# Attention and two expert layers on one core: q, k and v stored as the kernel reads them, no turning of q and k, and the attention units in a new order

## The chip, the cores and the metric

The kernel runs on one NeuronCore of a Trainium2 chip. The metric is the device time of one execution in microseconds (us). Engines are named as in the profile: PE (TensorE matmuls; PEld is its weight load), DVE (VectorE), ACT (ScalarE), POOL (GpSimd) and SP (SyncE, which here only issues transfers).

## What is computed

All in float32. Attention over 4 batches, 8 heads, 576 tokens, head size 64, in two forms that are added; then two mixture-of-experts layers over 2304 tokens, 512 channels, 8 experts, hidden size 1024.

```python
q_d, k_d, v_d = mean over groups of 4 tokens of q, k, v          # 144 pooled tokens
out_up    = repeat(softmax(q_d k_d^T / 8) v_d, 4)                # "pooled" part
out_local = softmax(where(|i - j| < 4, q k^T / 8, -1e9)) v       # "local" part, a band of 7 keys
x = (out_up + out_local) as (2304, 512)
x = moe(x, top-1 expert, with an output gate)
return moe2(x, top-1 expert)
```

The expert layers are the same in both kernels.

## The kernel before

The program has two stages. The first is the attention; the second, the routing and the two expert layers, is not touched.

**Units.** The attention is cut into 34 units. A *pooled* unit p`b``pair` (16 of them) does one batch and one pair of heads on the 144 pooled tokens. A *local* unit l`i` (18) does 128 tokens, all 8 heads, each half of 64 queries against its 70 keys. The class `Order` writes the units down by hand. Slot k of the main loop runs, on each engine in its own instruction stream, a step of up to five units:

- PE: `scores(k)`, then `turn_probs(k-2)` (transposes of the probabilities), `rows(k-4)` and later `gate_logits(k-4)` for local units, with `times_v(k-3)` between.
- DVE: `maxima(k)` (reads the scores from psum, adds the mask or subtracts the maximum), `add_pooled(k-3)` for a local unit, `sums(k)` (waits for the exponentials; row sums and reciprocals).
- POOL: `shift(k)` (subtracts the row maximum, local units only) and `normalise(k)`; in some slots also one of three additions `sum_v` of a batch's pooled v.
- ACT: `exps(k)` and the copies out of psum: `probs_out(k-2)`, `rows_out`, `pooled_out`, `logits_out`.

The scores have two sets of psum banks and the turned probabilities one, so PE can be about one unit ahead of DVE in the scores, and DVE takes the units strictly one after another.

**Turning q and k.** q and k lie in memory as (batch, head, token, 64). `load_raw` (SP) brings a tile of 128 tokens in pieces of 256 bytes into q_raw and k_raw (three buffers each). `turn_tile` (PE, L1041) transposes the 4 head pairs of each into the psum banks 4 and 5, which the turned probabilities use too; `tile_out` (ACT, L539 and L542) copies them to qT and kT; `pool_tile` (DVE, L730 and L734) sums groups of 4 tokens into q_pool and k_pool. There are 18 tiles: 0 to 4 ahead of slot 0, the others at the end of the slots that the names give (`l0:9` turns tile 9 at the end of the slot of l0):

```python
names = ("p00:5 p01:6 p02:7 p03:8 l0:9 l1:10 l2 p10:11 l3:12 p11 p12 p13:13 l4:14 l5:15 p20:16 l6:17 p21 l7 "
         "p22 l8 p23 l9 p30 l10 p31 l11 p32 l12 p33 l13 l14 l15 l16 l17").split()
```

**v.** `load_windows` brings the 70 rows of v for each half of a local unit (four buffers), `load_v4` the rows of a batch for the pooled v. v_win is zeroed by DVE first, since the windows at a batch's edge are filled in part.

**After the attention** PE, DVE and ACT wait for the last gate logits (`l_copy`); DVE L817 is the first instruction of the routing. The weights of the first expert are loaded by SP behind its last v window.

## Time and profile before

| | us |
|---|---|
| median of 3 runs | 819.39 (818.09 to 820.52) |
| the profiled execution's own time | 821.36 |
| its span, first to last instruction | 819.7 |
| PE busy (share of the span) | 759.1 (93%) |
| DVE busy | 496.1 (61%) |
| ACT busy | 353.5 (43%) |
| POOL busy | 196.5 (24%) |

The shares are means over two stages of different kinds. The attention takes the span up to 194.0 us, where L817 starts; the rest is the expert layers. A row of the timeline gives the start, the duration of the group, engine, line, operation and how many instructions it holds, in brackets the idle time before it.
### The profile page before, as it was taken

The page shows a single profiled execution, that of the slowest core. Times are in us where ns is not written, and L with a number is a line of the kernel's source. Part 1 is how long each engine was busy: PE and PEld are TensorE (multiplying, and loading weights), DVE is VectorE, ACT ScalarE, POOL GpSimd, SP SyncE. Part 2 cuts the span into 40 slices and gives each one's busy share as a digit, 9 for nine tenths or more (in the row PEclk, how much of TensorE's full clock was granted, in tenths as well). Part 3 has the DMA queues.
Part 4 walks back from the last instruction along what each step waited for, and adds up shares of the span by engine and source line. Part 5 has one row for each costly group of instructions (what it writes and reads, how often), then busy time and mean ns, then how long its engine had stood idle before and what let it go on. Part 6 is the DMA issues. An engine that isn't in the chain of part 4 may idle for free.

```text
span 819.7 us, 15862 instructions
## 1 busy us (share of the span) xinstructions
PE 759.1 (93%) x5011; PEld 625.6 (76%) x5012; DVE 496.1 (61%) x944; ACT 353.5 (43%) x466; POOL 196.5 (24%) x241
## 2 busy tenths in 40 slices
PE   4588988898999999999999988899999999999994
PEld 3477877787788877888777867778888888888883
DVE  6667666644985897888988866831435433455210
ACT  3345455444154463545552624013536534556321
POOL 1565465430111121112111100102211211221211
PEclk9978699876999999999999998989999999999997
DMA  9988632255691464445655430431444641662110
GB/s 171 192 171 191 136 83 82 70 174 214 222 361 48 151 233 154 141 141 170 227 179 205 136 133 27 142 117 40 151 141 153 220 146 61 209 207 80 38 38 17
DMA packets 101288, 118.18 MB, mean 144 GB/s; under 512 B 63231, under 2 KB 67839, under 8 KB 101120
## 3 DMA queue, kind: packets, MB, share of 16 engines
q1 hardware_dynamic: 90256, 88.22, 36.8%
q0 software_dynamic: 7200, 22.55, 8.0%
q10 hardware_dynamic: 3792, 6.87, 2.3%
q8 instruction: 26, 0.43, 0.2%
q14 instruction: 14, 0.11, 0.0%
HBM read 100.58 MB, written 18.09 MB: 145 GB/s over the span
## 4 chain that ended last, share of the span: by engine, by line
PE 63%; DVE 14%; issue 9%; ACT 3%; SPq 3%; DVEq 2%; POOL 2%; DMA 2%; ACTq 0%; POOLq 0%
PE psum L1232 15%; PE psum L1204 14%; PE psum L1210 8%; PE psum L1237 7%; PE psum L1219 3%; DVE w_lo L797 3%; DVE psum L955 2%; PE psum L1190 2%; PE psum L1124 2%; SPq L319 2%; PE psum L1085 2%; PE psum L1108 2%; PE psum L1041 2%; DVE l_now L955 1%; PE psum L1252 1%
## 5 line engine op out<-in xcount | busy, mean ns | idle before, releaser
L797 DVE TENSOR_TENSOR w_lo<-staged,w_hi 128x1024 f32 (+1 forms) x128 | 148.1, 1219 | 25.6 <-issue 21.8
L1232 PE MATMUL psum<-w_hi,hid_hi 128*128 128x512 f32 x352 | 141.7, 402 | 4.5 <-ACT hid_hi L656 2.9
L1204 PE MATMUL psum<-w_hi,x_hi 128*128 128x512 f32 x352 | 142.8, 406 | 1.6 <-ACT x_hi L635 1.6
L1204 PE MATMUL psum<-w_lo,x_hi 128*128 128x512 f32 x352 | 140.1, 398 | 0.0
L944 DVE TENSOR_TENSOR hid_lo<-psum,hid_hi 128x1024 fp32r<-128x1024 f32 x44 | 53.7, 1220 | 140.7 <-ACT hid_hi L656 140.7
L1232 PE MATMUL psum<-w_lo,hid_hi 128*128 128x512 f32 x352 | 137.9, 392 | 0.0
L606 ACT ACTIVATE w_hi<-staged 128x1024 f32 (+1 forms) x128 | 124.7, 1048 | 2.5 <-issue 2.5
L629 ACT ACTIVATE y_sb<-psum,gate_list 128x512 f32<-128x512 f32 x44 | 30.3, 689 | 203.0 <-PE psum L1237 200.0
L955 DVE CUSTOM_DVE_ANT_0 psum<-y_sb,wg 128x512 f32<-128x512 f32 x168 | 109.8, 724 | 0.0
L1210 PE MATMUL psum<-w_hi,x_lo 128*128 128x512 f32 x352 | 90.0, 397 | 3.4 <-DVE x_lo L938 3.4
L649 ACT ACTIVATE hid<-psum 128x1024 f32<-128x1024 f32 x44 | 45.1, 1026 | 101.2 <-PE psum L1210 101.2
L1237 PE MATMUL psum<-w_hi,hid_lo 128*128 128x512 f32 x352 | 87.1, 389 | 0.0
L1210 PEld LDWEIGHTS psum<-w_hi,x_lo 128*128 128x128 f32 x352 | 65.7, 188 | 21.4 <-DVE x_lo L938 6.0
L1232 PEld LDWEIGHTS psum<-w_hi,hid_hi 128*128 128x128 f32 x352 | 66.2, 188 | 18.7 <-issue 5.6
L1204 PEld LDWEIGHTS psum<-w_hi,x_hi 128*128 128x128 f32 x352 | 66.6, 189 | 15.4 <-DVE w_lo L797 2.0
L1204 PEld LDWEIGHTS psum<-w_lo,x_hi 128*128 128x128 f32 x352 | 66.6, 189 | 14.7
L1237 PEld LDWEIGHTS psum<-w_hi,hid_lo 128*128 128x128 f32 x352 | 66.1, 188 | 13.7
L1232 PEld LDWEIGHTS psum<-w_lo,hid_hi 128*128 128x128 f32 x352 | 66.2, 188 | 13.1
L938 DVE TENSOR_TENSOR x_lo<-psum,x_hi 128x512 fp32r<-128x512 f32 x44 | 30.2, 687 | 49.0 <-ACT x_hi L635 39.3
L505 POOL DMA_INDIRECT out<-y_sb,dst_now x22 | 22.6, 1026 | 116.0 <-ACT y_sb L629 111.5
L1219 PE MATMUL psum<-ident,hid 128*128 128x128 f32 x352 | 47.3, 279 | 0.0
L488 POOL DMA_INDIRECT x_in<-x_rows,src_now x19 | 23.3, 1227 | 98.5 <-PE psum L1190 98.5
(179 smaller groups left out, 997.0 us busy)
## 6 DMA issues: line engine op xcount, KB each, us to landing
staged<-in_moe_w SPq DMA_DIRECT2D x128, 512.0 KB, 5.5
y_rows<-y_sb POOLq DMA_DIRECT2D x22, 256.0 KB, 4.5
v<-in_v SPq DMA_DIRECT2D x8, 576.0 KB
x_rows<-x_out ACTq DMA_DIRECT2D x18, 256.0 KB, 3.5
q_raw<-in_q SPq DMA_DIRECT2D x16, 256.0 KB, 5.1
k_raw<-in_k SPq DMA_DIRECT2D x16, 256.0 KB, 5.2
v_win<-in_v SPq DMA_DIRECT2D x28, 140.0 KB
wg<-in_w_gate_t ACTq DMA_DIRECT2D x1, 2048.0 KB, 9.5
```

The lines of the kernel that those rows point to most:

```text
L606: a.activation(w_hi[:, bass.ds(slot + c * PIECE, PIECE)], staged[:, c * PIECE:(c + 1) * PIECE], ACT.Copy).then_inc(hi_done[half], 1)
L629: a.activation(y_sb[:, :], psum[:, 5, :], ACT.Copy, scale=gate_list[:, bass.ds(j, 1)]).then_inc(y_ev, 1)
L649: a.activation(hid[:, :].rearrange("p (c n) -> p c n", c=2), psum[:, 0:2, :], ACT.Relu).then_inc(h_ev, 1)
L797: w.tensor_tensor(w_lo[:, at], staged[:, c * PIECE:(c + 1) * PIECE], w_hi[:, at].bitcast(F32), ALU.subtract).then_inc(lo_done[half], 1)
L938: w.tensor_tensor(lo, psum[:, 4, :], hi.bitcast(F32), ALU.subtract).then_inc(x_inT_ev, 1)
L944: w.tensor_tensor(lo, psum[:, 2:4, :], hi.bitcast(F32), ALU.subtract).then_inc(hT_lo, 1)
L955: w.tensor_tensor_reduce(psum[:, 6 + e % 2, :], y_sb[:, :], wg2[:, e, :], 1.0, 0.0, ALU.mult, ALU.add, l_now[:, e:e + 1]).then_inc(l_step, 1)
L1204: m.matmul(psum[:, c, :], x_hi[:, i, :], wt[:, o:o + 512], start=(i == 0 and wt is w_hi), stop=False)
L1210: ins = m.matmul(psum[:, c, :], x_lo[:, i, :], w_hi[:, o:o + 512], start=False, stop=(i == KD - 1))
L1219: ins = m.transpose(psum[:, 2 + i // 4, (i % 4) * P:(i % 4 + 1) * P], hid[:, i * P:(i + 1) * P], ident[:, :])
L1232: m.matmul(psum[:, 5, :], hid_hi[:, i, :], wt[:, o:o + DM], start=(i == 0 and wt is w_hi), stop=False)
L1237: ins = m.matmul(psum[:, 5, :], hid_lo[:, i, :], w_hi[:, o:o + DM], start=False, stop=(i == KF - 1))
```

## The change

The program's inputs are laid out otherwise in memory, outside of the timed execution: q_cols and k_cols hold, for each pair of heads, 128 rows (2 heads x 64) by tokens, which is what qT and kT are; k_cols and v_rows have 3 rows of zeros at both ends of every batch (582 instead of 576); v_rows holds whole token rows of 512.

- `load_qk` brings kT and qT directly: batch 0 pair by pair (kT and qT of one pair, a semaphore each), later batches whole. q_raw, k_raw, `turn_tile`, `tile_out`, and the zeroing of v_win and of kT's edges are gone. qT now holds all tokens.
- `pool_tile` (18 times, 4 pairs of 128 tokens) becomes `pool_pair` (16 times, one pair of 576 tokens). Two come ahead of slot 0; then the pair of the pooled unit k+2 is summed at the end of slot k.
- The constant tables and the masks of DVE move from ahead of everything to slot 2 (`tables`), and PE's wait for the gate weights to the first `gate_logits`.
- The order of the units is new, and so are the slots of `sum_v`. The psum banks 4 and 5 serve the turned probabilities alone.

```diff
-        names = ("p00:5 p01:6 p02:7 p03:8 l0:9 l1:10 l2 p10:11 l3:12 p11 p12 p13:13 l4:14 l5:15 p20:16 l6:17 p21 l7 "
-                 "p22 l8 p23 l9 p30 l10 p31 l11 p32 l12 p33 l13 l14 l15 l16 l17").split()
-        self.first = [0, 1, 2, 3, 4]
...
+        names = ("p00 p01 p02 p03 l0 p10 l1 p11 l2 p12 l3 p13 l4 p20 l5 p21 l6 p22 l7 p23 l8 "
+                 "l9 p30 l10 p31 l11 p32 l12 p33 l13 l14 l15 l16 l17").split()
+        self.units = [("pooled", int(u[1]), int(u[2])) if u[0] == "p" else ("local", int(u[1:])) for u in names]
         self.n = len(self.units)
         self.slots = range(self.n + 4)
```

```diff
+            def load_qk(b, pairs, done):
+                for cols, dram, rows in ((kT, k_cols, SP_ROWS), (qT, q_cols, S)):
+                    sp.dma_start(cols[:, pairs, b * rows:(b + 1) * rows],
+                                 dram[:, pairs, b * rows:(b + 1) * rows]).then_inc(done, 16)
...
+            load_qk(0, slice(0, 1), qk_first[0])
+            load_qk(0, slice(1, 2), qk_first[1])
             load_v4(0)
-            for t in range(len(order.first), len(order.first) + RAW):
-                load_raw(t)
-            sp.wait_ge(zeroed, 1)
-            for i in range(WINDOWS):
-                load_windows(i)
+            load_qk(0, slice(2, 3), qk_first[2])
+            load_qk(0, slice(3, 4), qk_first[3])
+            load_windows(0)
+            load_windows(1)
+            load_qk(1, slice(0, HP), qk_in[1])
+            load_windows(2)
+            load_windows(3)
             for slot in order.slots:
-                for t in order.turned(slot):
...
                     b, f = order.v_steps[slot]
                     if f == FACTOR - 1 and b + 1 < B:
                         load_v4(b + 1)
+                        if b + 2 < B:
```

```diff
+            def tables():
+                w.memset(src_list[:, :], 0).then_inc(tok_table, 1)
+                w.memset(ends[:, 0:1], 0.0).then_inc(tok_table, 1)
+                dve.wait_ge(tok_table, 8)
...
+                first, last = slice(0, BAND), slice(KS - BAND, KS)
+                for kind, rows, cols in ((1, lower, first), (2, lower, last), (2, higher, first), (3, higher, last)):
+                    chain.link(w.memset(mask[rows, kind, cols], NEG))
+
+            def pool_pair(b, pair):
+
+                at = b % 2 * SD
+                dve.wait_ge(qk_first[pair] if b == 0 else qk_in[b], 32)
+                w.tensor_reduce(k_pool[:, pair, at:at + SD],
+                                kT[:, pair, b * SP_ROWS + BAND:b * SP_ROWS + BAND + S].rearrange("p (j f) -> p j f", f=FACTOR),
                                 X_AXIS, ALU.add).then_inc(pooled, 1)
-                dve.wait_ge(k_ev, t + 1)
-                w.tensor_reduce(k_pool[:, :, at:at + POOL_COLS],
-                                kT[:, :, BAND + t * P:BAND + (t + 1) * P].rearrange("p a (j f) -> p a j f", f=FACTOR),
+                w.tensor_reduce(q_pool[:, pair, at:at + SD],
...
+            pool_pair(0, 1)
             for k in order.slots:
+                if k == 2:
+                    tables()
                 if order.unit(k):
                     maxima(k)
                 if order.unit(k - 3, "local"):
                     add_pooled(k - 3)
                 if order.unit(k):
                     sums(k)
-                for t in order.turned(k):
-                    pool_tile(t)
```

**PE, early in the attention.** The names read written tile, operands, shape and count. In the kernel before, in the slots of p10, l3 and the start of p11's (L1041 turns q and k, L1055 and L1067 are pooled and local scores, L1085 and L1079 turn local and pooled probabilities, L1108 and L1098 are the products with v, L1118 rows, L1124 gate logits):

```order
L1085 MATMUL psum<-ident,prob2 70x128 x8
L1108 MATMUL psum<-turned0,v_win 64x64 x16
L1041 MATMUL psum<-ident,q_raw 128x128 x4
L1041 MATMUL psum<-ident,k_raw 128x128 x4
L1067 MATMUL psum<-kT,qT 64x70 x16
L1085 MATMUL psum<-ident,prob0 70x128 x8
L1118 MATMUL psum<-ident,xT0 128x128 x4
L1108 MATMUL psum<-turned1,v_win 64x64 x16
L1041 MATMUL psum<-ident,q_raw 128x128 x4
L1041 MATMUL psum<-ident,k_raw 128x128 x4
L1124 MATMUL psum<-wg1,xT0 128x16 x4
L1055 MATMUL psum<-k_pool,q_pool 72x144 x4
```

and in the changed kernel, in the slots of l2 and p12 and the start of l3's (L986 is the local scores, L969 the pooled ones, L1004 and L998 turn probabilities, L1027 and L1017 are the products with v, L1037 rows, L1045 gate logits):

```order
L986 MATMUL psum<-kT,qT 64x70 x16
L1004 MATMUL psum<-ident,prob0 70x128 x8
L1037 MATMUL psum<-ident,xT0 128x128 x4
L1017 MATMUL psum<-turned1,v_sum 64x144 x4
L1045 MATMUL psum<-wg1,xT0 128x16 x4
L969 MATMUL psum<-k_pool,q_pool 72x144 x4
L998 MATMUL psum<-ident,dprob1 72x72 x8
L1027 MATMUL psum<-turned0,v_win 64x64 x16
L986 MATMUL psum<-kT,qT 64x70 x16
L1004 MATMUL psum<-ident,prob2 70x128 x8
L1037 MATMUL psum<-ident,xT1 128x128 x4
L1017 MATMUL psum<-turned1,v_sum 64x144 x4
```

The transposes of q_raw and k_raw are gone, and from here on a slot with local scores (L986) is followed by one with pooled scores (L969).

**DVE, around two units of that stretch.** Before, the sums of l0, the pooling of one tile, and l1, the pooling of the next:

```order
L763 TENSOR_REDUCE row_sum<-prob1 128x8
L764 RECIPROCAL row_sum<-row_sum 128x8
L730 TENSOR_REDUCE q_pool<-qT 128x4x32
L734 TENSOR_REDUCE k_pool<-kT 128x4x32
L751 TENSOR_TENSOR prob2<-psum,mask 128x8x70
L754 TENSOR_REDUCE row_max<-prob2 128x8
L763 TENSOR_REDUCE row_sum<-prob2 128x8
L764 RECIPROCAL row_sum<-row_sum 128x8
L730 TENSOR_REDUCE q_pool<-qT 128x4x32
L734 TENSOR_REDUCE k_pool<-kT 128x4x32
```

Changed, the same from p10 over the pooling of one pair of batch 1, l1, to p11:

```order
L693 TENSOR_REDUCE dsum<-dprob2 72x4
L694 RECIPROCAL dsum<-dsum 72x4
L661 TENSOR_REDUCE k_pool<-kT 128x144
L664 TENSOR_REDUCE q_pool<-qT 128x144
L681 TENSOR_TENSOR prob0<-psum,mask 128x8x70
L684 TENSOR_REDUCE row_max<-prob0 128x8
L693 TENSOR_REDUCE row_sum<-prob0 128x8
L694 RECIPROCAL row_sum<-row_sum 128x8
L675 TENSOR_REDUCE dmax<-psum 72x4
L676 TENSOR_TENSOR dprob1<-psum,dmax 72x4x144
L703 TENSOR_TENSOR xT0<-psum,d_out 128x512
L693 TENSOR_REDUCE dsum<-dprob1 72x4
```

The pooling moved from behind most early units to behind each pooled unit, and one instruction now reads 576 columns instead of 512. It goes on so up to p32.

**SP, from the last tiles ahead of slot 0 to the first v4.** Before, with eight transfers of whole tiles up to and including the first row:

```order
L319 DMA k_raw<-in_k 128x8x64
L319 DMA q_raw<-in_q 64x8x64 x2
L319 DMA k_raw<-in_k 64x8x64 x2
L327 DMA v4<-in_v 72x8x256 x2
L319 DMA q_raw<-in_q 128x8x64
```

Changed, from the second pair's qT on (three transfers stand ahead of it):

```order
L273 DMA qT<-in_q_cols 128x576
L281 DMA v4<-in_v_rows 72x2048 x2
L273 DMA kT<-in_k_cols 128x582
L273 DMA qT<-in_q_cols 128x576
L273 DMA kT<-in_k_cols 128x582
L273 DMA qT<-in_q_cols 128x576
```

The first scores needed tiles 0 to 4 (12 transfers) and now need kT and qT of one pair (2 transfers).

## Rows read from the trace of the kernel before

**Rows 1.** The lines view up to 196.6 us: turning of q and k.

```profile
L1041 PE MATMUL psum<-ident,q_raw 128*128 128x128 f32 x72 | 17.1, 382 | 18.5 <-DMA k_raw<-in_k 7.7 <-DMA wg_cols<-in_w_gate 6.5 <-ACT kT L542 2.1
...
L1041 PE MATMUL psum<-ident,k_raw 128*128 128x128 f32 x72 | 16.3, 371 | 0.0
```

**Rows 2.** Timeline, DVE: a local, then a pooled unit, no tile pooled.

```profile
140.36 0.73 DVE L751 TENSOR_TENSOR prob<-psum,mask 128x560 f32<-128x560 f32 x1
...
144.75 0.71 DVE L745 TENSOR_REDUCE dmax<-psum 72x4 f32<-72x576 f32 x1
...
147.88 0.73 DVE L751 TENSOR_TENSOR prob<-psum,mask 128x560 f32<-128x560 f32 x1
```

**Rows 3.** Timeline, DVE: the pooling of one tile between two units.

```profile
54.05 0.63 DVE L730 TENSOR_REDUCE q_pool<-qT 128x128 f32<-128x512 f32 x1
...
55.19 0.73 DVE L751 TENSOR_TENSOR prob<-psum,mask 128x560 f32<-128x560 f32 x1
```

**Rows 4.** Timeline, PE: two slots of local scores at the lower clock.

```profile
160.12 1.21 PE L1067 MATMUL psum<-kT,qT 64*64 64x70 f32 x32
...
167.10 1.21 PE L1067 MATMUL psum<-kT,qT 64*64 64x70 f32 x32
...
170.09 1.98 PE L1108 MATMUL psum<-turned,v_win 70*64 70x64 f32 x32
172.00 0.39 PE L1067 MATMUL psum<-kT,qT 64*64 64x70 f32 x4
```

**Rows 5.** Timeline, PE: parts of a pooled slot at the lower clock.

```profile
89.66 1.17 PE L1079 MATMUL psum<-ident,dprob 72*72 72x72 f32 x8
90.76 1.23 PE L1098 MATMUL psum<-turned,v_sum 72*64 72x144 f32 x8
...
93.82 1.24 PE L1055 MATMUL psum<-k_pool,q_pool 64*72 64x144 f32 x8
94.99 0.43 PE L1085 MATMUL psum<-ident,prob 128*70 128x128 f32 x1
```

**Rows 6.** Windows of the attention: busy time of each engine, clock, DMA share, GB/s.

```profile
78.00:97.00 19.00, 19.00 (x170) 15.68 (x168) 11.91 (x20) 8.10 (x16) 12.73 (x9) 0.50 0.55 115
...
119.00:158.00 39.00, 33.05 (x589) 28.03 (x587) 26.19 (x45) 20.17 (x38) 22.27 (x18) 1.00 0.28 79
160.00:175.00 15.00, 14.92 (x177) 12.47 (x175) 9.26 (x16) 4.89 (x8) 7.83 (x7) 0.50 0.24 62
177.00:186.00 9.00, 8.49 (x122) 7.73 (x116) 2.92 (x5) 4.22 (x8) 1.12 (x1) 1.00 0.87 305
```

**Rows 7.** Timeline, PE: what it did before the clock fell at 77 us.

```profile
73.59 0.71 PE L1098 MATMUL psum<-turned,v_sum 72*64 72x144 f32 x8
74.82 1.06 PE L1124 MATMUL psum<-wg,xT 128*128 128x16 f32 x8 [0.52 <-ACT x_out L566]
75.82 0.71 PE L1055 MATMUL psum<-k_pool,q_pool 64*72 64x144 f32 x8
76.46 0.69 PE L1079 MATMUL psum<-ident,dprob 72*72 72x72 f32 x8
```

**Rows 8.** Timeline, DVE: the first table and the last piece of the mask.

```profile
5.46 0.08 DVE L700 MEMSET src_list<- 128x27 int32 x1
...
7.71 0.30 DVE L723 MEMSET mask<- 64x3 f32 x3
```

**Rows 9.** The DMA view: a small transfer at the start, KB and us to landing.

```profile
wg<-in_w_gates ACTq DMA_DIRECT2D x1, 32.0 KB, 3.9
```

**Rows 10.** Windows: a stretch in which only expert weights are loaded.

```profile
192.00:195.00 3.00, 2.73 (x12) 2.62 (x13) 0.89 (x3) 0.31 (x2) 0.00 (x0) 0.50 1.05 404
```

**Rows 11.** Timeline, DVE: the mask is added to the scores of l0.

```profile
44.11 0.73 DVE L751 TENSOR_TENSOR prob<-psum,mask 128x560 f32<-128x560 f32 x1
```

**Rows 12.** Timeline, DVE: the same for l14.

```profile
159.81 0.70 DVE L751 TENSOR_TENSOR prob<-psum,mask 128x560 f32<-128x560 f32 x1
```

**Rows 13.** Timeline, DVE: the first instruction behind the attention.

```profile
194.04 0.30 DVE L817 TENSOR_REDUCE r_col<-logits 128x18 f32<-128x144 f32 x1 [5.36 <-ACT logits L572]
```

More of the change, by code:

```diff
@@ L260, in attention_moe @@
         lo_done = [sem("w1_lo_done"), sem("w2_lo_done")]
-        qk_in = [sem(f"qk_in{r}") for r in range(RAW)]
+        qk_first = [sem(f"qk_first{pair}") for pair in range(HP)]
+        qk_in = [None] + [sem(f"qk_in{b}") for b in range(1, B)]
         v_in = [sem(f"v_in{r}") for r in range(WINDOWS)]
@@ L582, in exps @@
                                  scale=SCALE / FACTOR ** 2).then_inc(s_exp, 1)
-            for t in order.first:
-                tile_out(t)
             for k in order.slots:
@@ L786, in _ @@
                     sums(k)
-                for t in order.turned(k):
-                    pool_tile(t)
+                if order.unit(k + 2, "pooled"):
+                    pool_pair(*order.units[k + 2][1:])
             def split_low(half, n, slot):
@@ L1024, in _ @@
             pe.wait_ge(ident_done, 1)
-            pe.wait_ge(consts, 8)
-            pe.wait_ge(wg_in, 32)
-            def banks_free(use):
-                if use:
-                    tiles = sum(1 for key, n in order.bank_use.items() if key[0] == "tile" and n < use)
-                    pe.wait_ge(k_ev, tiles)
-                    if use > tiles:
-                        pe.wait_ge(bank_read, use - tiles)
-            def turn_tile(t):
-                banks_free(order.bank_use["tile", t])
-                pe.wait_ge(qk_in[t % RAW], qk_loads(t))
-                for bank, raw, done in ((tr, q_raw, turned_q), (tr + 1, k_raw, turned_k)):
-                    for i in range(HP):
-                        ins = m.transpose(psum[:, bank, i * P:(i + 1) * P], raw[:, t % RAW, i * P:(i + 1) * P],
-                                          ident[:, :])
-                    ins.then_inc(done, 1)
             def scores(k):
@@ L1071, in turn_probs @@
             def turn_probs(k):
-                banks_free(order.bank_use["unit", k])
+                pe.wait_ge(bank_read, k)
                 pe.wait_ge(s_norm, k + 1)
@@ L1131, in stay_busy @@
                     m.matmul(psum[:, 2, 0:P], earlier[:, :], ones[:, :], start=True, stop=True)
-            for t in order.first:
-                turn_tile(t)
             for k in order.slots:
@@ L1143, in _ @@
                     times_v(k - 3)
-                for t in order.turned(k):
-                    turn_tile(t)
                 if order.unit(k - 4, "local"):
```

165 lines of the change are left out of this document (53 added, 112 removed).

## The prediction

> **What bounds the kernel now.** I read the page first, then the windows by stage, the timeline of DVE and of PE in the attention, and the chain of waits. The change touches only the attention, which ends at 194.0 us of 819.7 [rows 13]; the other 625.7 us hold the same instructions on the same data, so I take them as unchanged. The reader should look for two cadences in the attention.
>
> The first is DVE's. It takes unit after unit, and in each it waits for POOL and ACT (the shift and the exponential) before it can sum. A local unit takes 144.75 - 140.36 = 4.39 us and a pooled one 147.88 - 144.75 = 3.13 us, 7.52 us for the two [rows 2]. Where a tile is pooled behind a unit, 55.19 - 54.05 = 1.14 us come on top [rows 3]. No engine is full then: from 119 to 158 us PE is busy for 33.05 of 39 us [rows 6].
>
> The second is PE's at its lower clock. In two long stretches the granted clock is 0.50, which is 1.2 GHz, and PE is busy for 19.00 of 19 and 14.92 of 15 us [rows 6]. There PE sets the pace: a slot with local scores and all its other steps takes 167.10 - 160.12 = 6.98 us [rows 4]. A slot with pooled scores holds L1055, 94.99 - 93.82 = 1.17 us, L1079, 90.76 - 89.66 = 1.10 us [rows 5], and L1108, 172.00 - 170.09 = 1.91 us [rows 4], together 4.18. So a pair of units costs PE 11.16 us at 1.2 GHz and DVE 7.52 us at 2.4 GHz. Which of the two holds decides what the change is worth.
>
> **The change part by part.**
>
> *The start.* Before, l0 reached DVE at 44.11 us [rows 11]. Now four pooled units go first behind the pooling of one pair each. A small transfer at the start took 3.9 us to land [rows 9]; kT and qT of a pair are 0.59 MB, and loads in long rows ran at 404 GB/s [rows 10], so 1.5 us each. From an issue at 1 us the first pair lands at about 5 us (not before 4; at half that rate 6.5). A reduction of 512 columns costs 1.14 / 2 = 0.57 us, so two of 576 cost 1.14 x 576 / 512 = 1.28. The sum on DVE: first pair pooled 6.3, second 7.6, unit 0 ends at 10.7, the third pair waits for its data behind v4 (2.96 MB at that rate, 7.3 us, plus the latency: 12), pooled 13.3, unit 1 ends 16.4, fourth pair 17.7, the tables and masks, which took 8.0 - 5.5 = 2.5 us [rows 8] and are now in line, 20.2, units 2 and 3 26.5, one more pooling 27.8. So l0 starts at about 28 instead of 44 us: 16 us earlier. If every load ran at half the rate, it would be 33.
>
> *What is removed.* The 144 transposes of q and k were 17.1 + 16.3 = 33.4 us of PE [rows 1], and ACT no longer copies them out. At 2.4 GHz this was no bound behind l0, since DVE's cadence was longer than PE's work; it buys nothing there. At 1.2 GHz it buys all it took, about 2 us a tile.
>
> *What is moved.* The order of units behind l0 has the same 18 local and 12 pooled units. The pooling is not less: 9 tiles were pooled behind l0, 9 x 1.14 = 10.3 us of DVE, and now 11 pairs up to l14, 11 x 1.28 = 14.1 us. They lie behind pooled units, up to p32, where before 119 to 158 us had none. A pair of units so costs DVE 7.52 + 1.28 = 8.80 us. Behind the pooling the next local unit waits, with its shift on POOL, its exponential on ACT and its turning on PE.
>
> *PE's clock.* This is the disputed term. At 8.80 us a pair, PE has 33.05 / 39 x 7.52 = 6.4 us of work at 2.4 GHz, and stands for the rest. The clock fell at 77 us after PE had done L1098, L1124, L1055 and L1079, the pooled steps and the gate logits, with one gap of 0.52 us and no transpose over 128 rows among them [rows 7]. The new order puts just these steps in a row in every pair (L1045, L969, L998), has no transposes of q and k to fill in, and spreads them over 17% more time than from 119 to 158 us, where the clock held at 1.00 [rows 6]. So I take it that the clock falls soon behind l0 and comes back for short whiles. The low stretches before lasted about 20 and 17 us with PE full. If a low stretch of 20 us (1.8 pairs) is followed by a high one of 4 to 5 us (0.5 pair), 0.8 of the pairs run low. The bounds are none and all.
>
> The Trainium skill speaks for the other case (TensorE: Matmul & The Clock Gate, section Why this matters for your kernels): a kernel that leaves no long idle gaps between its bursts keeps the full clock. By it the new gaps, about 2 us and spread, would do no harm, and the time would be that of the second case below. The trace disagrees in part, since the fall at 77 us has no gap longer than 0.52 us ahead of it [rows 7].
>
> *Hidden.* SP has fewer and longer transfers. Batch 1 (2.4 MB behind 4.1 MB) is on chip by about 21 us, before its first pooling at 26.5; the later batches are issued more than 20 us ahead. `sum_v` on POOL takes the gap while ACT and DVE work; if it came in the way it would cost its 2.4 us once or twice. The first weights of the experts follow the last v window as before.
>
> **The sum.** PE's slots 6 to 29, from l1 to l13, are 12 pairs. Slot 6 turns the probabilities of l0, so it starts at about 28 + 4.4 + 0.6 = 33 us. Then l14 reaches DVE at 33 + 1.3 + 12 x 8.80 = 139.9 us if no pair runs low, at 168.2 if all do, and with 0.8 at 34.3 + 12 x (0.8 x 11.16 + 0.2 x 8.80) = 162.6 us. Before it was 159.81 us [rows 12]: +2.8. The last 34.2 us of the attention, from l14 to 194.04, hold the same work. They had 9 us at full clock with PE busy for 8.49 [rows 6], which would take as much again if the clock were low; I put a quarter of it, 2 us. So +5 us on the profiled execution's own 821.4, 826.4 us. That execution lies 2.0 above the median of the runs shown, so the forecast for the median is 824.5 us.
>
> **The rivals.**
>
> *Mostly low clock (my forecast), chance 0.48.* The range of this case alone goes from 0.75 of the pairs low to all, with the whole 8.5 us in the tail: 822 to 836 us.
>
> *The clock holds, chance 0.32, the other sign.* PE is bound by DVE in nearly all pairs and l14 comes at 139.9 us, 19.9 us early; 799.5 us for the median. With up to 0.6 of the pairs low it is 816 us at most. For it: from 119 to 158 us the same pairs, without turning, held 1.00 for 39 us. Against it: they came every 7.52 us, not 8.80. It decides from the point where fewer than 0.7 of the pairs run low: there 12 x 2.36 x 0.7 = 19.8 us eat what the start and the removed transposes gave.
>
> *The gains and the clock cancel, chance 0.16.* Between 0.62 and 0.75 of the pairs low: 817 to 822 us. It needs no other mechanism, only other shares.
>
> *The start is late, chance 0.04.* If pairs 2 and 3 of batch 0 or v4 land late, the whole start shifts by 5 us, which PE at the low clock does not make up: about 829 us. The transfers of v4 and v_win use 72 and 70 partitions, and no row shows their rate in long rows.
>
> **How the numbers follow.** A difference under 0.3% (2.5 us) can hardly be told from none here. Slower by more means over 821.9 us: the first case and the last, 0.52, less 0.03 of them that lies at the edge, so 0.49. Within 0.3%, 816.9 to 821.9 us: the third case with that edge, less its own lower end, 0.18. Faster: the second case with that lower end, 0.33. The range takes both main cases in: 802 to 836 us; it leaves out a clock that holds without any fall, and a fall in all pairs with a late start as well, about 0.15 together.
>
> **What would show it.** Right: l0's mask at 26 to 31 us; two reductions of some 0.65 us behind each pooled unit; windows between 35 and 160 us with a granted clock near 0.6 and PE busy over 95%; local units on DVE that come 11 us apart for a pair, with DVE waiting for L986; ACT without the copies. Wrong: a granted clock near 1.00 with pairs 8.8 us apart, and the attention's end near 175 us; then the forecast misses by 25 us. An end of the attention over 205 us would say that even the low-clock pair was priced too small, for example since the copies of the turned probabilities (ACT) are waited for there.

## The result and the profile after

| | before | after |
|---|---|---|
| median | 820.35 us (813.58 to 829.2, 20 runs) | 813.08 us (806.66 to 816.75, 20 runs) |
| profiled execution, its span | 821.36, 819.7 us | 811.11, 809.4 us |
| l0's mask on DVE | 44.1 us [rows 11] | 34.0 us |
| l14's mask on DVE | 159.8 us [rows 12] | 152.5 us |
| end of the attention | 194.0 us [rows 13] | 184.2 us |

The ratio of after to before is 0.9908, 95% interval 0.9889 to 0.9927: faster by 0.9%. The forecast was 824.5 us and 0.49 for slower; it was wrong in its direction, though 813.1 lies in its range of 802 to 836. What lies behind the attention took 809.4 - 184.2 = 625.2 us, and 625.7 before, so all of the difference between these two executions is in the attention. It splits in three: l0 comes 10.1 us earlier, l0 to l14 takes 118.5 us instead of 115.7, 2.8 more, and l14 to the end 31.7 instead of 34.2, 2.5 less. The 20 executions after had mean clocks of 0.934 to 0.954 and the profiled one 0.942, so it is an ordinary one. A ratio leaves out executions more than 1.5% above the fastest of their kernel, and a median does not, so the two can differ by a few us.

The kernel before had a chain of PE, ACT and DVE for each of the five tiles ahead of unit 0. Its timeline of DVE shows the waits (start us, duration, engine, line, operation, and in brackets the idle time ahead of it and who ended it):

```profile
10.94 0.69 DVE L730 TENSOR_REDUCE q_pool<-qT 128x128 f32<-128x512 f32 x1 [1.12 <-ACT qT L539]
...
19.38 0.69 DVE L730 TENSOR_REDUCE q_pool<-qT 128x128 f32<-128x512 f32 x1 [1.58 <-ACT qT L539]
...
22.26 0.75 DVE L745 TENSOR_REDUCE dmax<-psum 72x4 f32<-72x576 f32 x1 [1.34 <-PE psum L1055]
```

This chain, tile by tile turned, copied out and pooled, is gone from the start of the kernel after. How much of the earlier start is due to it and how much to the loads and the moved tables was not tried apart. The timeline of DVE and GpSimd in the start of the kernel after:

```profile
5.13 0.75 DVE L661 TENSOR_REDUCE k_pool<-kT 128x144 f32<-128x576 f32 x1 [3.95 <-DMA qT<-in_q_cols]
...
8.70 0.74 DVE L675 TENSOR_REDUCE dmax<-psum 72x4 f32<-72x576 f32 x1
...
15.85 0.75 DVE L661 TENSOR_REDUCE k_pool<-kT 128x144 f32<-128x576 f32 x1 [3.91 <-DMA qT<-in_q_cols]
...
21.60 2.34 POOL L404 TENSOR_TENSOR v_sum<-v_sum,v 72x1024 f32<-72x1024 f32 x1
...
21.82 2.22 DVE L640 CAST iota_row<-iota_i 128x128 f32<-128x128 int32 x1
...
26.37 0.75 DVE L675 TENSOR_REDUCE dmax<-psum 72x4 f32<-72x576 f32 x1
...
34.01 0.73 DVE L681 TENSOR_TENSOR prob<-psum,mask 128x560 f32<-128x560 f32 x1
```

The first pair is pooled from 5.13 us, and unit 0 starts at 8.70, which before the change was at 22.26 us. Then DVE loses time twice: until 15.85 us for the third pair of q and k, and in the tables, where one cast of 128x128 takes 2.22 us, and the tables as a whole 21.68 to 26.33, 4.65 us. So l0 comes at 34.0 us, 10.1 us earlier than before, not 16.

Behind l0, the same view shows DVE's pair (from l3 to l4) and the masks that begin the three long pairs and end them: l5 and l6, l9 and l10, l11 and l12. The last two rows are l14 and the end of the attention:

```profile
60.48 0.73 DVE L681 TENSOR_TENSOR prob<-psum,mask 128x560 f32<-128x560 f32 x1
...
63.97 0.75 DVE L693 TENSOR_REDUCE row_sum<-prob 128x8 f32<-128x568 f32 x1 [2.00 <-ACT prob L517]
...
64.87 0.71 DVE L675 TENSOR_REDUCE dmax<-psum 72x4 f32<-72x576 f32 x1
...
68.00 0.72 DVE L661 TENSOR_REDUCE k_pool<-kT 128x144 f32<-128x576 f32 x1
...
69.30 0.73 DVE L681 TENSOR_TENSOR prob<-psum,mask 128x560 f32<-128x560 f32 x1
...
78.12 0.73 DVE L681 TENSOR_TENSOR prob<-psum,mask 128x560 f32<-128x560 f32 x1
...
88.27 0.72 DVE L681 TENSOR_TENSOR prob<-psum,mask 128x560 f32<-128x560 f32 x1
...
110.28 0.73 DVE L681 TENSOR_TENSOR prob<-psum,mask 128x560 f32<-128x560 f32 x1
...
120.71 0.73 DVE L681 TENSOR_TENSOR prob<-psum,mask 128x560 f32<-128x560 f32 x1
...
129.54 0.73 DVE L681 TENSOR_TENSOR prob<-psum,mask 128x560 f32<-128x560 f32 x1
...
140.60 0.72 DVE L681 TENSOR_TENSOR prob<-psum,mask 128x560 f32<-128x560 f32 x1
...
152.52 0.70 DVE L681 TENSOR_TENSOR prob<-psum,mask 128x560 f32<-128x560 f32 x1
...
184.21 0.30 DVE L750 TENSOR_REDUCE r_col<-logits 128x18 f32<-128x144 f32 x1 [5.37 <-ACT logits L511]
```

A pair takes 69.30 - 60.48 = 8.82 us: 4.39 for the local unit (64.87 - 60.48) and 3.13 for the pooled one (68.00 - 64.87), as in [rows 2], and 1.30 for the pooling (69.30 - 68.00). In the local unit DVE waits 2.00 us for the exponential. The pair from l5 to l6 takes 10.15 us, from l9 to l10 10.43, and from l11 to l12 11.06; every other pair with a pooling is at 8.82 or 8.83. The windows of the kernel after (busy time of PE, PEld, DVE, ACT, POOL with counts, granted clock, DMA share, GB/s) answer to [rows 6]:

```profile
34.00:54.00 20.00, 15.27 (x196) 12.04 (x196) 13.95 (x24) 7.06 (x12) 14.37 (x11) 1.00 0.53 156
54.00:60.50 6.50, 6.17 (x82) 5.31 (x82) 5.10 (x10) 3.06 (x6) 2.61 (x3) 0.50 1.01 334
...
71.50:88.00 16.50, 15.34 (x179) 13.06 (x178) 11.35 (x20) 5.72 (x11) 10.44 (x8) 0.50 0.45 125
88.50:101.50 13.00, 11.17 (x207) 9.26 (x205) 8.64 (x16) 6.83 (x13) 4.51 (x4) 1.00 0.21 69
102.00:115.00 13.00, 12.08 (x114) 10.18 (x115) 9.34 (x17) 4.65 (x8) 11.84 (x8) 0.50 0.15 49
...
126.00:142.50 16.50, 16.50 (x164) 13.81 (x164) 11.48 (x19) 6.12 (x11) 5.25 (x6) 0.50 0.19 63
...
34.00:152.00 118.00, 104.69 (x1396) 87.44 (x1398) 81.53 (x138) 48.33 (x89) 64.47 (x49) 0.77 0.37 115
```

The clock falls several times and comes back each time. From l0 to l14 its mean is 0.77, so 2 x (1 - 0.77) = 0.46 of the time is at 1.2 GHz; the forecast took 0.8. And in three of the four low stretches from l0 to l14 PE is not full: 6.17 of 6.5, 15.34 of 16.5 and 12.08 of 13 us. Only in the last is it, 16.50 of 16.5.

**The theory after the result.** DVE's chain sets the pace behind l0 in both kernels; the gain is the earlier start; a low stretch of the clock costs only what goes beyond PE's idle time in the pairs, and PE's part of the removed turning had been in that idle time too. Rivals: the removed turning is what pays; the order of the units is what pays; PE or its clock sets the pace.

### The profile page after: what moved, and what is told of

Its sections match the earlier page's. It is cut to its first block, busy times and chain, and to the rows that moved or that the text cites. A ratio compares the mean times of both kernels' runs of the same rounds, so it can differ in the third digit from the quotient of the medians.

```text
span 809.4 us, 15472 instructions
## 1 busy us (share of the span) xinstructions
PE 743.0 (92%) x4867; PEld 610.0 (75%) x4868; DVE 493.3 (61%) x937; ACT 333.4 (41%) x430; POOL 195.0 (24%) x241
## 3 DMA queue, kind: packets, MB, share of 16 engines
q1 hardware_dynamic: 35552, 88.32, 33.6%
## 4 chain that ended last, share of the span: by engine, by line
PE 57%; DVE 21%; issue 9%; ACT 3%; DMA 3%; DVEq 2%; POOL 2%; SPq 0%; ACTq 0%; POOLq 0%
PE psum L1149 15%; PE psum L1121 14%; PE psum L1127 7%; PE psum L1154 7%; DVE w_lo L730 4%; PE psum L1136 3%; DVE psum L888 2%; PE psum L1045 2%; PE psum L1107 2%; POOL prob L379 2%; PE psum L1004 2%; DMA qT<-in_q_cols 1%; PE psum L1027 1%; DVE l_now L888 1%; DMA staged<-in_moe_w 1%
## 5 line engine op out<-in xcount | busy, mean ns | idle before, releaser
L584 ACT ACTIVATE hid<-psum 128x1024 f32<-128x1024 f32 x44 | 45.2, 1027 | 101.2 <-PE psum L1127 100.5
```

The costliest lines, as they stand in the source:

```text
L584: a.activation(hid[:, :].rearrange("p (c n) -> p c n", c=2), psum[:, 0:2, :], ACT.Relu).then_inc(h_ev, 1)
```

## The experiments

All times are medians; the ratio is to the kernel before, run on the same chip. l0, l14 and end are the two masks and the end of the attention in the profiled execution, which can be any of the executions of its kernel (those of "order back", "pool in gap", "gap, tables, v behind" with and without fillers, and the last are the longest of theirs, that of "tables early, v's sum later" the shortest); low is the time at 1.2 GHz from l0 to l14, from the granted clock. Runs are compared by their ratios, since they were on several chips.

| run | us | ratio, 95% interval | l0 | l14 | end | low |
|---|---|---|---|---|---|---|
| before | 820.4 | 1 | 44.1 | 159.8 | 194.0 | 30 |
| after | 813.1 | 0.9908 (0.9889 to 0.9927) | 34.0 | 152.5 | 184.2 | 55 |
| order back | 813.9 | 0.9914 (0.9890 to 0.9939) | 32.1 | 151.1 | 188.4 | 52 |
| turning back on PE | 814.1 | 0.9905 (0.9876 to 0.9933) | 34.0 | 151.6 | 183.9 | 41 |
| start given back | 823.0 | 1.0056 (1.0018 to 1.0094) | 42.7 | 159.5 | 197.7 | 44 |
| before, filled | 826.5 | 1.0087 (1.0058 to 1.0116) | 45.2 | 166.9 | 197.5 | 1 |
| two fillers | 809.2 | 0.9874 (0.9841 to 0.9906) | 33.6 | 147.3 | 179.5 | 3 |
| one filler | 809.5 | 0.9872 (0.9822 to 0.9921) | 33.8 | 149.7 | 180.8 | 10 |
| tables early | 809.9 | 0.9856 (0.9831 to 0.9882) | 28.9 | 147.8 | 182.7 | 38 |
| tables early, v behind | 811.1 | 0.9883 (0.9842 to 0.9923) | 31.5 | 151.1 | 183.1 | 48 |
| tables early, v's sum later | 809.8 | 0.9896 (0.9842 to 0.9949) | 28.7 | 144.3 | 176.0 | 41 |
| pool in gap | 799.8 | 0.9743 (0.9709 to 0.9777) | 33.9 | 138.3 | 175.7 | 18 |
| gap, tables | 803.5 | 0.9790 (0.9740 to 0.9839) | 29.1 | 141.8 | 176.8 | 38 |
| gap, tables, v behind | 800.8 | 0.9711 (0.9662 to 0.9760) | 30.4 | 143.0 | 177.9 | 41 |
| gap, tables, v behind, two fillers | 804.5 | 0.9798 (0.9771 to 0.9826) | 31.0 | 144.5 | 177.1 | 0 |
| gap, tables, one filler | 798.4 | 0.9749 (0.9711 to 0.9788) | 29.3 | 138.4 | 168.0 | 0 |
| gap, tables, v's sum later | 801.9 | 0.9783 (0.9731 to 0.9834) | 30.1 | 136.5 | 171.4 | 27 |
| the same, one filler | 794.4 | 0.9689 (0.9645 to 0.9733) | 32.6 | 142.7 | 172.3 | 17 |

### The order of the units, back

```diff
-        names = ("p00 p01 p02 p03 l0 p10 l1 p11 l2 p12 l3 p13 l4 p20 l5 p21 l6 p22 l7 p23 l8 "
-                 "l9 p30 l10 p31 l11 p32 l12 p33 l13 l14 l15 l16 l17").split()
+        names = ("p00 p01 p02 p03 l0 l1 l2 p10 l3 p11 p12 p13 l4 l5 p20 l6 p21 l7 "
+                 "p22 l8 p23 l9 p30 l10 p31 l11 p32 l12 p33 l13 l14 l15 l16 l17").split()
...
-        for b, slots in enumerate(((0, 1, 2), (4, 5, 6), (11, 12, 13), (19, 20, 21))):
+        for b, slots in enumerate(((0, 1, 2), (5, 6, 7), (11, 12, 13), (18, 19, 20))):
```

> The changed kernel with the units and their v steps back in the order of the kernel before; layout, loads and the missing turning stay. Theory (the gain is the earlier start, and behind l0 the DVE chain, which the order leaves as long as it was, sets the pace): 811 to 817 us, as the changed kernel's 813. Rival (the new order is what pays, or what takes back part of the gain): more than 5 us away on either side, with the attention stage, not the start, longer or shorter by that much.

0.9914 beside 0.9908: the order is worth nothing that can be measured. The rival falls.

### Turning given back to PE

```diff
+                if k in (4, 5, 7, 8, 11, 12, 13, 14, 15):
+                    for cols in (qT, kT):
+                        for i in range(HP):
+                            m.transpose(psum[:, 2 * (k % 2), 0:P], cols[:, i, 0:P], ident[:, :])
                 if order.unit(k, "pooled"):
```

> The changed kernel with 72 transposes of 128x128 given back to PE, in nine groups of eight ahead of the scores of units 4, 5, 7, 8 and 11 to 15; they write a bank that the scores overwrite, nothing reads them, and DVE and ACT evict nothing for them. It measures what PE's part of the turning costs now. Theory (PE idles some 2 us a pair beside the DVE chain): a group hides mostly where the clock is high and is partly on the path where it is low: +1 to +5 us, 814 to 818. Rival (PE sets the pace, and its removed turning was the gain): nine times some 1.1 to 1.5 us, +10 to +14, 823 to 827.

The lines view of this run up to 150 us:

```profile
L965 PE MATMUL psum<-ident,qT 128*128 128x128 f32 x36 | 7.7, 351 | 2.6 <-DVE dprob L676 2.6
L965 PE MATMUL psum<-ident,kT 128*128 128x128 f32 x36 | 7.2, 339 | 0.0
```

PE did 14.9 us more work, and the time was 0.9905 of before, beside 0.9908: at or under the lower end of what the theory gave. PE had the time free, with 41 us of low clock in between; that is 14 us less than without the added work, so what is measured is the work and its effect on the clock together. The rival (+10 to +14) falls for PE's part behind l0. What this run doesn't try is ACT's copying out and the waits at the start, where before the change each 128 tokens were turned, copied and pooled in a row.

### Where DVE's pair goes: the pooling in the gap

A pooling is moved from behind the sums of a unit to ahead of the sums of a local unit.

```diff
+            later = [u for u in order.units if u[0] == "pooled"][5:]
...
+                if order.unit(k, "local") and later:
+                    pool_pair(*later.pop(0)[1:])
                 if order.unit(k):
                     sums(k)
-                if order.unit(k + 2, "pooled"):
+                if order.unit(k + 2, "pooled") and k < 4:
                     pool_pair(*order.units[k + 2][1:])
```

> The changed kernel with each pooling of batches 1 to 3 moved on DVE from behind a unit's sums to between the maxima and the sums of a local unit, where DVE waits some 2.0 us for POOL and ACT and a pooling takes 1.29. Theory (DVE's chain sets the pace): eleven pairs go from 8.82 to 7.52 us, up to 14 less, of which the low clock gives back part because PE's lead is gone: 799 to 806 us. Rival (PE or the clock sets the pace, DVE only follows): no change, 809 us or more, with PE's waits gone and DVE waiting in their place.

DVE's timeline of this run:

```profile
64.94 0.73 DVE L681 TENSOR_TENSOR prob<-psum,mask 128x560 f32<-128x560 f32 x1
65.70 0.74 DVE L684 TENSOR_REDUCE row_max<-prob 128x8 f32<-128x560 f32 x1
66.35 0.74 DVE L661 TENSOR_REDUCE k_pool<-kT 128x144 f32<-128x576 f32 x1
67.01 0.74 DVE L664 TENSOR_REDUCE q_pool<-qT 128x144 f32<-128x576 f32 x1
68.43 0.74 DVE L693 TENSOR_REDUCE row_sum<-prob 128x8 f32<-128x568 f32 x1 [0.68 <-ACT prob L517]
...
72.46 0.73 DVE L681 TENSOR_TENSOR prob<-psum,mask 128x560 f32<-128x560 f32 x1
```

The pair takes 72.46 - 64.94 = 7.52 us, and of the 2.00 us of waiting 0.68 is left. The time fell by 13.3 us to 799.8: in its range. From l0 to l14 it is 104.4 us in place of 118.5, near the eleven poolings of 1.30 us. This shows that DVE's chain, with its wait, set the pace; no work was taken away, one wait was filled.

### The start: tables early, v behind the pairs

```diff
-                if k == 2:
-                    tables()
...
                 if order.unit(k):
                     sums(k)
+                if k == 0:
+                    tables()
```

> The changed kernel with the DVE block of tables and masks moved from unit 2 to behind unit 0's sums, where DVE waits for the third pair's data from 9.9 to 15.9 us. Theory (the start is a chain of DVE, 4.65 us of it the tables, 2.2 of these a cast that ran while GpSimd summed v): 4 to 5 us come off the start and l0's mask goes from 34.0 to about 30; the time 808 to 811 us. Second reading to be seen in the same trace: the cast takes 0.2 us where no GpSimd sum runs. Rival (the loads or PE at low clock set l0's start): l0's mask within 1 us of 34, time unchanged.

The timeline of this run, DVE and GpSimd:

```profile
11.95 0.23 DVE L640 CAST iota_row<-iota_i 128x128 f32<-128x128 int32 x1
...
28.94 0.73 DVE L681 TENSOR_TENSOR prob<-psum,mask 128x560 f32<-128x560 f32 x1
...
36.70 2.34 POOL L401 TENSOR_TENSOR v_sum<-v 72x1024 f32<-72x1024 f32 x1 [5.06 <-DMA v<-in_v_rows]
```

The cast takes 0.23 us here, as it did before the change. In the kernel after it was held for 2.22 us, and ended 0.1 us after GpSimd's sum, which had begun at 21.60 and took 2.34. The Trainium skill (SBUF — State Buffer, section Who interferes with whom) says that a cast, where it can use a two-port mode, and a GpSimd instruction lock each other out of a shared port pair for a whole instruction; the two traces agree with it, 2.22 us beside the sum and 0.23 without. l0 came 5.1 us earlier, as the theory had it; the time fell by 3.2 us by the medians and by 4.3 by the ratios, so it can't be told from the 5.1 of the start, and l14 to the end of the attention took 35.0 us beside 31.7. The last row shows one new wait: GpSimd stands 5.06 us for batch 1's v.

```diff
-            load_v4(0)
             load_qk(0, slice(2, 3), qk_first[2])
             load_qk(0, slice(3, 4), qk_first[3])
+            load_v4(0)
```

> The run with the tables early, and besides the load of batch 0's v moved on SP's queue from ahead of the third and fourth pairs of q and k to behind them. Theory (the third pair's data, landed at 15.9 us, was what unit 2 waited for because v, 2.3 MB, went ahead of it): the third pair lands near 12, l0's mask goes from 28.9 to 26 or 27, the time from 809.9 to 807 or 808. Rival (v is then the late one: GpSimd sums it for unit 0's product, which waits for it): l0's mask within 1 us of 28.9 or later, 810 us or more.

The rival held: v was then late. GpSimd's first sum, in this run's timeline, and what DVE waited for behind it:

```profile
17.86 2.34 POOL L401 TENSOR_TENSOR v_sum<-v 72x1024 f32<-72x1024 f32 x1 [13.20 <-DMA v<-in_v_rows]
...
23.88 0.75 DVE L693 TENSOR_REDUCE dsum<-dprob 72x4 f32<-72x580 f32 x1 [2.29 <-ACT dprob L520]
```

The third pair was pooled at 14.27 us in place of 15.53, v summed from 17.86 in place of 13.67, and l0 came at 31.5, 2.6 us later. In each of the two orders tried, what goes last on SP's queue is late. (The 2.3 MB in the expectation are too much: v of a batch is two transfers of 576 KB, 1.2 MB.)

### The start, given back

```diff
-                    chain.link(w.tensor_reduce(top, banks, X_AXIS, ALU.max))
+                    for _ in range(13 if k == 3 else 1):
+                        chain.link(w.tensor_reduce(top, banks, X_AXIS, ALU.max))
```

> The changed kernel with unit 3's reduction of maxima made thirteen times over in place of once (the same values), which puts about 9.5 us on DVE ahead of l0 and nothing behind it. Theory (the gain of the change is the earlier start, carried through to the end one for one): l0's mask at 43 to 44, as before the change, and 820 to 823 us. Rival (a late start is caught up behind, by PE's lead or by the clock): 817 us or less.

```profile
28.82 10.19 DVE L676 TENSOR_REDUCE dmax<-psum 72x4 f32<-72x576 f32 x13
...
42.73 0.72 DVE L682 TENSOR_TENSOR prob<-psum,mask 128x560 f32<-128x560 f32 x1
```

With l0 at 42.7 us, 8.7 later, the time is 823.0 us, 9.9 over the kernel after by the medians and 12.1 by the ratios: in the median a late start goes through to the end at least one for one. In the profiled executions l14 came 7.0 us later and the end 13.5, since the tail took 38.2 us at a mean clock of 0.63 in place of 31.7 at 0.78; so what exceeds 8.7 may be the clock. The start is worth at least the whole gain of 7.3 us: with l0 at 42.7 us the changed kernel is slower than the one before (1.0056, 1.0018 to 1.0094), whose l0 comes at 44.1. So the rest of the change costs a few us. An estimate from DVE's prices puts the added pooling first: between l0 and l14 lie 11 x 1.30 = 14.3 us of it after and 9 x 1.14 = 10.3 before, 4.0 more. That this is the cause was not tried by itself.

### The clock: idle matmuls

The filler is a matmul that nothing reads; two of them a unit, then one, and in the second case four more in the slots behind the last unit.

```diff
                     pe.wait_ge(s_read, k - 1)
+                if k >= 4:
+                    for _ in range(2):
+                        m.matmul(psum[:, 2 * (k % 2), 0:256], ident[:, :], qT[:, 0, 0:256], start=True, stop=True)
```

> The changed kernel with two matmuls of 128x256 that nothing reads ahead of the scores of each unit from unit 4 on, some 0.8 us a unit and 1.6 a pair at full clock, so that PE hardly idles between l0 and l14. It asks whether PE's idle 2 us a pair are why its clock falls. If they are (the clock stays high, and PE's work of about 8.6 us a pair still fits beside DVE's 8.82): 806 to 812 us, mean clock of 34:150 at 0.95 or more. If they aren't (low stretches come as before, and in them PE needs some 14 us a pair): 820 to 840 us, mean clock at most 0.8.

> The changed kernel with one idle matmul of 128x256 a unit and four behind the last, and nothing else. It prices the low clock: DVE needs 8.82 us a pair, PE with the filler 7.8. Theory (the low clock costs the changed kernel some 5 us between l0 and l14 and 3 to 5 behind it): l0 to l14 in 113.5 to 114, 805 to 808 us. Rival (one is too few beside 8.82 us pairs, where PE still waits a us a pair): low stretches come back, 810 us or more.

The windows from l0 to l14 of the run with two:

```profile
34.00:147.00 113.00, 103.00 (x1472) 82.00 (x1472) 81.41 (x138) 48.34 (x88) 64.51 (x48) 0.98 0.39 119
```

The first came out as its first case. The clock held: 0.98 in place of 0.77, and l0 to l14 took 147.3 - 33.6 = 113.8 us in place of 118.5, every pair with a pooling at 8.82 to 8.84. So the low clock cost the kernel after 4.7 us there. In the whole time it is 3.8 us by the medians and 2.8 by the ratios, which is hardly clear of the intervals. One filler left 10 us of low clock and one pair of 11.3 us, l0 to l14 took 115.9 us where 113.5 to 114 were expected, and the time, 809.5 us, is the same: between the 805 to 808 of the theory and the 810 of the rival, so it decides for neither.

> The kernel before the change, its turning in place, with four matmuls of 128x128 that nothing reads ahead of the scores of each unit from unit 4 on, near the PE time of the two of 128x256 that gave the changed kernel 809.2 us. Theory (at a held clock DVE sets the pace of both kernels and they differ by the start alone): 817 to 820 us, ten over 809.2, with l0 to l14 as long as the 113.8 us there. Rival (the turning of batches 1 to 3 costs the pairs something once the clock's part is away): l0 to l14 5 us or more over 113.8, 823 us or more.

```profile
126.65 0.74 DVE L751 TENSOR_TENSOR prob<-psum,mask 128x560 f32<-128x560 f32 x1 [0.20 <-PE psum L1070]
...
135.38 0.74 DVE L751 TENSOR_TENSOR prob<-psum,mask 128x560 f32<-128x560 f32 x1 [0.20 <-PE psum L1070]
...
126.00:146.00 20.00, 18.97 (x300) 16.36 (x299) 12.81 (x22) 8.46 (x16) 8.58 (x9) 1.00 0.26 70
```

It came out as the rival had it, 826.5 us, but it doesn't speak for the rival. Behind l8 the kernel before has pairs without pooling, 7.52 us on DVE [rows 2]; with the fillers PE is busy for 18.97 of 20 us and sets 135.38 - 126.65 = 8.73 us a pair. From l8 to l14 that is 48.9 us in place of 42.7; up to l8 the two are alike, 72.8 and 73.0 us. The filler cost what it should have measured, so this run leaves the turning of the kernel before open at a held clock; the run with the turning given back is the evidence for PE's part. Something is left to explain: DVE's prices for the units and tiles from l0 to l8 of the kernel before are 8 x 4.39 + 7 x 3.13 + 9 x 1.14 = 67.3 us, and the two took 5.7 and 5.5 us more. Whether turning and ACT's copies are in these waits no run shows.

### All together

> Poolings in the gaps, tables early and v behind the pairs, all in one. Theory (two chains in series, start and pairs, so the gains add): the 799.8 us of the poolings run less the 3.2 to 6 of the start, 794 to 797. Rival (with the poolings gone PE has no lead, and what the start gives is lost to the clock behind it): 798 us or more.

> Poolings in the gaps and the tables early, with v left where it was, since the run with v behind the pairs had l0's mask at 31.5 us where the tables alone gave 28.9. Theory (start and pairs add): l0's mask near 29, the time that of the poolings run less 3 to 5 us, 795 to 797. Rival (the clock takes what the start gives): 798 or more, with more low clock between l0 and l14 than the 17.5 us of the poolings run.

The first gave what its parts add up to: the poolings alone have 0.9743 and the start took 0.0025 off (0.9883 beside 0.9908), which makes 0.9718, and 0.9711 was measured. By that ratio it took 796.7 us, inside the theory's range; by the median, 800.8, it is the rival's, and the interval of 4 us each way holds both. The second did not: 0.9743 less the 0.0052 of the tables is 0.9691, and it has 0.9790 (0.9740 to 0.9839). In it the profile shows two things, first a wait (the waits view from 37 to 51 us, and GpSimd's timeline):

```profile
DVE row_sum L693 <- ACT prob L517: 5.1, 1, 5.1
POOL v_sum L401 <- DMA v<-in_v_rows: 4.5, 1, 4.5
...
36.35 2.34 POOL L401 TENSOR_TENSOR v_sum<-v 72x1024 f32<-72x1024 f32 x1 [4.51 <-DMA v<-in_v_rows]
```

GpSimd waits 4.51 us for batch 1's v with l0's normalising and l1's shift queued behind it, and l1 to l2 takes 49.1 - 37.1 = 12.0 us in place of 7.5. The second is the clock: 38 us low between l0 and l14 where the poolings alone had 18, and PE, at 7.5 us a pair on DVE, has little idle time to pay for it. How much of the miss is the clock's was not tried by itself.

```diff
-        for b, slots in enumerate(((0, 1, 2), (4, 5, 6), (11, 12, 13), (19, 20, 21))):
+        for b, slots in enumerate(((0, 1, 2), (5, 6, 7), (11, 12, 13), (19, 20, 21))):
```

> Poolings in the gaps and tables early, and GpSimd's three sums of batch 1's v in slots 5 to 7 in place of 4 to 6. Theory (with l0 at 29 us GpSimd stood 4.5 us at slot 4's sum, waiting for v, with l0's normalising queued behind it; one slot on v is there): l1 to l2 goes from 12.0 to about 8.8 us, attention 3 us shorter, 797 to 801. Rival (the clock sets what the run gives, and v's wait is beside the path): l1 to l2 shorter, but the time unchanged at 802 or more.

> The changed kernel with the tables early and batch 1's v summed one slot later, poolings where they were. Theory (an earlier start is carried through one for one where no new wait stands in its way): l0 at 29 us, 5 before the changed kernel's, l14 at 147.5 or earlier, 806 to 809 us. Rival (what v's wait took, the low clock takes now): as with the tables early alone, 809 to 812.

With the sum one slot later the wait is 0.97 us (GpSimd, tables early):

```profile
35.36 2.35 POOL L401 TENSOR_TENSOR v_sum<-v 72x1024 f32<-72x1024 f32 x1 [0.97 <-DMA v<-in_v_rows]
```

l1 to l2 is 7.5 us again with the poolings in the gaps and 8.8 with the tables early alone, and attention ended 5.3 and 6.8 us earlier in the profiled executions. Yet the ratios, 0.9783 and 0.9896, don't differ from those of the same kernels without the move (0.9790, 0.9856) by more than their intervals. The executions of the second go from 802.9 us at a mean clock of 0.955 to 812.4 at 0.936, and one to 816.8. So that wait is gone, and what it was worth is not shown.

> Poolings in the gaps, tables early, v behind the pairs, and the same two idle matmuls of 128x256 ahead of each unit's scores. With DVE at 7.5 us a pair PE, at 7.0 without them, would need 8.6. If the clock holds: PE sets 8.6 us a pair, 12 us over the same kernel without them, 806 to 810 less what the low clock took from that one. If it doesn't hold: 830 us or more.

> The same, and one matmul of 128x256 that nothing reads ahead of the scores of each unit from unit 4 on and in the four slots behind the last unit; at 0.28 us to 0.4 each. Theory (PE's waits are what lets its clock fall; two such matmuls a unit held it through the stage, and with DVE at 7.5 us a pair they made PE the bound at 8.67): with one the pair comes to 7.5 to 8.0 us at a clock that stays high, attention ends near 165, 788 to 794 us and a smaller spread between runs. Rival (one is too little, the clock falls as without them): 796 us or more.

> The same with one idle matmul of 128x256 a unit and four behind the last. Theory (v's wait and the low clock are the two things that ate the gain, and they are separate): the 798.4 us of that filler run less 3 to 4, 794 to 796, attention over at 164 to 165. Rival (another wait takes its place): 797 or more.

Two fillers held the clock and made PE the bound, at 8.67 us a pair: 804.5 us, 3.7 over the same kernel without them by the medians and 7.1 by the ratios, and not 12. That one had 41 us of low clock in this stage in its profiled execution, the longest of its six, which is the likely reason. One held it too: no low clock from l0 to the end, 7.81 us a pair, 798.4 us, over the 788 to 794 expected; the wait for v was still in it, with 12.7 us from l1 to l2. The gaps, the tables, v's sum a slot later and one filler together gave the lowest time, 794.4 us, 0.9689 (0.9645 to 0.9733), 2.2% under the kernel after; its interval touches that of the filler alone (0.9711 to 0.9788). Its windows (this execution took 800.9 us, the longest of the six):

```profile
47.00:64.00 17.00, 15.99 (x149) 12.55 (x143) 11.48 (x19) 4.71 (x9) 8.72 (x8) 0.51 0.68 204
65.00:142.00 77.00, 71.98 (x1109) 57.11 (x1113) 60.77 (x101) 37.47 (x71) 46.37 (x35) 1.00 0.33 102
142.00:172.00 30.00, 28.02 (x462) 23.57 (x462) 13.83 (x24) 12.37 (x22) 10.10 (x9) 1.00 0.61 204
```

One low stretch of 17 us is left in it, from 47 to 64 us, in spite of the filler; behind it the clock stays at 1.00. The version with v behind the pairs and no filler, 0.9711, can't be told from it by the intervals, but its executions went from 792.4 to 806.3 us, those of the other from 791.8 to 800.9.

## Why the prediction was wrong

Two terms of the sum failed together and turned the sign: the share of the pairs at the low clock (0.8 forecast, 0.46 measured) and the price of such a pair (2.36 us forecast, 0.9 measured). A start 6 us later than forecast worked against them.

*What bounds the kernel.* Right for DVE: 7.52 us a pair without pooling, and with it 8.82 us where 8.80 were forecast. That DVE's pooling lies on the chain was right too, and the run with the poolings in the gap shows it.

*The start.* It failed by 6 us: l0 at 34.0, forecast 27.8. The third pair was pooled at 15.85 us instead of 12, and the tables took 4.65 us instead of 2.5, of which 2.0 were a cast locked out by GpSimd's sum (0.23 us in the run that moved it). The price of the tables was read from [rows 8], where GpSimd summed nothing beside them; the moved step met another neighbour. The two make up the 6 us: 3.9 from the third pair (pooled by 17.2 us instead of 13.3) and 2.1 from the tables. The forecast's own rival of a late start named the late third pair, with 5 us, and gave it a chance of 0.04.

*The removed turning.* "At 1.2 GHz it buys all it took" failed. 14.9 us of PE's part, given back behind l0, cost nothing that can be measured.

*The share of the low clock.* This is the largest miss. Forecast 0.8 of the pairs, measured 0.46 of the time from l0 to l14 (mean clock 0.77). Its high stretches between the low ones lasted 10 to 14 us, not the 4 to 5 assumed; the assumption had no row behind it, and [rows 6] has a high stretch of 39 us. With the forecast's other terms kept, this one alone would have brought l14 to 153.0 us and the forecast to faster, as its own boundary, fewer than 0.7, has it. With the start as it came it would not have been enough, and the price below is the other half.

*The price of a low pair.* 11.16 - 8.80 = 2.36 us was priced for each. It is PE's whole work at 1.2 GHz and holds only where PE is full through the pair. That was so in one pair, with PE's local scores 137.70 - 126.69 = 11.01 us apart and DVE's masks 11.06 (l11 to l12):

```profile
126.69 1.21 PE L986 MATMUL psum<-kT,qT 64*64 64x70 f32 x32
...
137.70 1.21 PE L986 MATMUL psum<-kT,qT 64*64 64x70 f32 x32
```

In the low stretch from 71.5 to 88 us PE could do 16.5 / 11.16 = 1.5 pairs where DVE would do 1.9: 0.4 pairs or 3.5 us short. Of these DVE felt 10.15 - 8.82 = 1.33 us; the other 2.2 are about what PE idles in one pair at the full clock, (20.00 - 15.27) / 20.00 x 8.82 = 2.1 us. The same estimate gives 0.6 and 1.4 us for the stretches from 102 to 115 and from 126 to 142.5 us, where DVE's pairs were 1.6 and 2.2 longer, so it has the kind of the cost and not its size. The stretch of 6.5 us cost nothing. The three long pairs are 1.33 + 1.60 + 2.24 = 5.2 us in all, and with the clock held the stage took 4.7 us less, or 4.7 / (0.46 x 12) = 0.9 us a low pair.

Put together for l14: forecast 162.6; + 6.0 for the start; - 12 x (0.8 - 0.46) x 2.36 = - 9.6 for the share; - 12 x 0.46 x 2.36 + 6.5 = - 6.5 for the price; 152.5, as measured. The 6.5 in it is what is left between the measured 118.5 us from l0 to l14 and the 112 of the forecast without any low pair, so the sum has to close; 4.7 of it are the low clock, and about 1.8 are in the stage with the clock held too, which took 113.8 us. The tail, forecast at +2 us, came out at 31.7 - 34.2 = -2.5 us, 4.5 us less, the next term in size; that its clock differed (14 us low in place of 24) is seen, that this is the cause was not tried.

*The rule on the clock.* The clock did fall with PE busy for 15.27 of 20 us ahead of it, where PE's longest wait was 2.53 us (for the L1004 group at 49.07), and it did stay up when fillers took most of those gaps. The forecast set aside what the Trainium skill says of kernels without long gaps (TensorE: Matmul & The Clock Gate, section Why this matters for your kernels), for the fall at 77 us [rows 7]. The runs are between the two: by that rule there would have been no fall, and by the forecast the clock would have been low for most of the stage.

*The rivals.* "The clock holds" named the right mechanism and its condition, fewer than 0.7 low, and 813.1 us is under its 816; its 799.5 us needs a clock that holds and a start at 28 us. With its own condition at 0.46 and the start as it came, the forecast's formula gives 152.5 + 6.5 = 159.0 for l14, which would have been 0.8 us before the 159.8 of before, and with the forecast's 2 us for the tail no gain at all. So the faster time needs the smaller price as well, which no case of the forecast had.

## What to carry over

Here a lower clock of PE cost only part of what PE's work at that clock exceeded DVE's pace by, since PE had idle time to give first: price the stretch, not each pair. When a step is moved, take its price with its new neighbours, as with the cast on DVE beside GpSimd's sum. When a chain on one engine sets the pace, look for its waits first: filling a wait of 2.00 us with 1.3 us of work that was already there gave 13 us, more than the change itself.
